# Moving a router's loads, biases, constants and tables off the path between attention and two expert layers

## The diff under test

- The small loads (modality ids, biases, layer 2's gate weights) are issued at the start of attention. VectorE builds a table of biases in attention, four steps before the end of its last round, in a buffer that is free by then, and adds it to the logits at attention's end.
- Both layers use one set of constants, the gather buffer and the `part` buffer included, built by GpSimd in layer 1 alone. Layer 1's first comparison waits for them; the two steps before it don't.
- The block of layer 1 ends without GpSimd's drain.
- The low parts of expert 0 in layer 1 are made behind the router's chain. Expert 1's first low part moves ahead of the second tile's input, and the job table from ahead of the tiles to behind expert 1's second low part.
- The gathers wait for the indices alone (`s_idx`); in layer 2 the table of experts of tiles is made behind the indices.

```diff
@@ -246,6 +251,12 @@
             load_qk(0, True, True)
             load_v(0, 0)
             load_gate()
+            modality, bias, gates = router
+            sp.dma_start(small.bs[:], bias.rearrange("(o m) e -> o m e", o=1).to_broadcast([C, 2, NE])).then_inc(s_in, 16)
+            sp.dma_start(small.mod[:], modality).then_inc(s_in, 16)
+            for i, w in enumerate(gates):
+                sp.dma_start(small.wg2[:, :, i * NE:(i + 1) * NE],
+                             w.rearrange("(k p) e -> p k e", p=128)).then_inc(s_in, 16)
...
@@ -593,8 +604,33 @@
                     dve.wait_ge(s_zd, states(u, n))
                     dve.tensor_tensor(Z[:, bl], Zd, Zt, ALU.add).then_inc(s_z, 1)
 
+                def token_bias():
+
+                    nonlocal link
+                    for i in range(2):
+                        dve.wait_ge(s_ks[i], 16 * (NST // 2) * NU)
...
+                    dve.wait_ge(s_in, 64)
...
+                    dve.tensor_copy(is_1, small.mod[:, :, 0]).then_inc(s_dve, 1)
+                    link += 1
+                    dve.wait_ge(s_dve, link)
+                    dve.tensor_scalar(is_0, is_1, -1.0, 1.0, ALU.mult, ALU.add)
+                    dve.tensor_tensor(other, in_1, of_1, ALU.mult).then_inc(s_dve, 1)
+                    link += 1
+                    dve.wait_ge(s_dve, link)
+                    dve.tensor_tensor(biases, in_0, of_0, ALU.mult).then_inc(s_dve, 1)
+                    link += 1
+                    dve.wait_ge(s_dve, link)
+                    dve.tensor_tensor(biases, biases, other, ALU.add).then_inc(s_dve, 1)
+                    link += 1
+                    dve.wait_ge(s_dve, link)
+
                 masked_scores(0)
                 for n in range(STEPS):
+                    if u + 1 == NU and n == STEPS - 4:
+                        token_bias()
                     if n + 1 < STEPS:
                         masked_scores(n + 1)
                     if n < STATE_STEPS:
@@ -607,6 +643,9 @@
                         turn_state(n)
                     if u + 1 < NU:
                         scan(dve, s_scan_v, 0, D, u + 1, links_at(n, 1))
+
+            dve.wait_ge(s_tf, NU * RING)
+            dve.tensor_tensor(L[:], L[:], biases, ALU.add)
...
-        ident = sb("ident", [128, 128])
-        tri = sb("tri", [P, P])
-        ones = sb("ones", [P, P])
-        io_e = sb("io_e", [P, NE])
-        io_lo = sb("io_lo", [P, 128])
-        io_t = sb("io_t", [P, NT])
-        io_128 = sb("io_128", [P, NJ])
-        seg = sb("seg", [P, NE, cols])
+        ident = shared.ident
+        tri, ones = shared.tri[0:P, 0:P], shared.ones[0:P, 0:P]
+        io_e, io_lo = shared.io_e[0:P], shared.io_lo[0:P]
+        io_t, io_128 = shared.io_t[0:P, 0:NT], shared.io_128[0:P, 0:NJ]
+        seg = shared.seg[layer - 1]
...
+        s_idx = sem("s_idx")
...
         if first:
             yT = room[:, KF + KD:KF + 2 * KD, :]
-            wg2 = sb("wg2", [128, KD, 2 * NE])
-            bs = sb("bs", [P, 2, NE])
-            mod = sb("mod", [P, cols, 2], I32)
+            wg2 = small.wg2
             zero = sb("zero", [128, DM])
             s_zero = sem("s_zero")
 
             s_ty, s_yt, s_lg, s_le, s_nz = [sem(n) for n in ("s_ty", "s_yt", "s_lg", "s_le", "s_nz")]
         else:
-            part = sb("part", [128, DM])
+            part = shared.part
             s_pg = sem("s_pg")
 
         GROUPS = [(c, min(c + 11, cols)) for c in range(0, cols, 11)]
 
-        block = ctx.enter_context(nc.Block())
+        block = ctx.enter_context(nc.Block(no_gpsimd_drain=first))
...
             if first:
-                sp.dma_start(bs[:], bias.rearrange("(o m) e -> o m e", o=1).to_broadcast([P, 2, NE])).then_inc(s_in, 16)
-                sp.dma_start(mod[:], modality).then_inc(s_in, 16)
-                for i, w in enumerate(gates):
-                    sp.dma_start(wg2[:, :, i * NE:(i + 1) * NE], w.rearrange("(k p) e -> p k e", p=128)).then_inc(s_in, 16)
-
-            if first:
-
-                sp.wait_ge(s_i0, 6)
+
+                sp.wait_ge(s_i0, 8)
                 sp.dma_start(blank.rearrange("(p j) d -> p j d", p=128),
                              zero[:].unsqueeze(1).to_broadcast([128, N // 128, DM])).then_inc(s_zero, 16)
             else:
...
         def _(g):
-            g.memset(ident[:], 0.0).then_inc(s_i0, 1)
-            g.memset(tri[:], 1.0).then_inc(s_i0, 1)
-            g.memset(ones[:], 1.0).then_inc(s_c, 1)
-            g.memset(seg[:], 1.0).then_inc(s_i0, 1)
...
             if first:
+                g.memset(shared.ident[:], 0.0).then_inc(s_i0, 1)
+                g.memset(shared.tri[:], 1.0).then_inc(s_i0, 1)
+                g.memset(shared.ones[:], 1.0).then_inc(s_c, 1)
+                for every in shared.seg:
...
 
                 g.iota(code[:, 0, :], [[P, cols]], base=1, channel_multiplier=1,
                        allow_small_or_imprecise_dtypes=True).then_inc(s_c, 1)
                 g.memset(NZ[:], 0.0).then_inc(s_i0, 1)
                 g.memset(zero[:], 0.0).then_inc(s_i0, 1)
-            else:
-                g.memset(part[:], 0.0).then_inc(s_i0, 1)
-            g.memset(xg[:], 0.0).then_inc(s_i0, 1)
-            g.wait_ge(s_i0, 6 if first else 5)
...
+                g.memset(shared.part[:], 0.0).then_inc(s_i0, 1)
+                g.memset(shared.xg[:], 0.0).then_inc(s_i0, 1)
+                g.wait_ge(s_i0, 8)
+                for every in shared.seg:
+                    g.memset(every[:, :, 0:1], 0.0).then_inc(s_c, 1)
+                g.affine_select(out=shared.ident[:], in_=shared.ident[:], compare_op=ALU.not_equal, fill=1.0, base=0,
...
+                g.affine_select(out=shared.tri[:], in_=shared.tri[:], compare_op=ALU.is_gt, fill=0.0, base=0,
...
-            g.wait_ge(s_tab, 1)
+            g.wait_ge(s_idx, 1)
             for t in range(3):
                 gather(t)
             for t in range(NT):
@@ -972,7 +1005,8 @@
 
         @block.tensor
         def _(pe):
-            pe.wait_ge(s_c, 9 if first else 8)
+            if first:
+                pe.wait_ge(s_c, 10)
             pe.wait_ge(s_pre, 1)
...
             if first:
-                first_split(0, 0)
-                first_split(0, 1)
-            dve.wait_ge(s_c, 9 if first else 8)
-            if first:
-                dve.wait_ge(s_in, 64)
-
-                step(dve.tensor_copy(ch[:, 0, :], mod[:, :, 0]))
-                step(dve.tensor_scalar(ch[:, 1, :], ch[:, 0, :], -1.0, 1.0, ALU.mult, ALU.add))
-                step(dve.tensor_tensor(tmp[:], over_e(ch[:, 1, :]), over_c(bs[:, 0, :]), ALU.mult))
-                step(dve.tensor_tensor(cand[:], over_e(ch[:, 0, :]), over_c(bs[:, 1, :]), ALU.mult))
-                step(dve.tensor_tensor(tmp[:], tmp[:], cand[:], ALU.add))
-                step(dve.tensor_tensor(tmp[:], L[:], tmp[:], ALU.add))
-                step(dve.tensor_reduce(ch[:, 2, :], tmp[:], AX.X, ALU.max))
-                step(dve.tensor_tensor(lgt[:], tmp[:], over_e(ch[:, 2, :]), ALU.subtract))
+                step(dve.tensor_reduce(ch[:, 2, :], L[:], AX.X, ALU.max))
+                step(dve.tensor_tensor(lgt[:], L[:], over_e(ch[:, 2, :]), ALU.subtract))
                 assert cnt[0] == ACT_AT[1]
-                first_of(tmp[:], ch[:, 2, :], oh[0][:])
+                dve.wait_ge(s_c, 10)
+                first_of(L[:], ch[:, 2, :], oh[0][:])
                 dve.nop().then_inc(s_pre, 1)
                 dve.wait_ge(s_act, 1)
                 step(dve.tensor_reduce(ch[:, 3, :], lgt[:], AX.X, ALU.add))
...
-            step(dve.tensor_tensor(tcmp[:, :, 0:NE - 1], tcmp[:, :, 0:NE - 1],
-                                   used[:, 1, 1:NE].unsqueeze(1).to_broadcast([P, NT, NE - 1]), ALU.mult))
-            step(dve.tensor_reduce(te[:, 3, :], tcmp[:, :, 0:NE - 1], AX.X, ALU.add))
...
+            def experts_of_tiles():
+
+                step(dve.tensor_tensor(tcmp[:, :, 0:NE - 1], tcmp[:, :, 0:NE - 1],
+                                       used[:, 1, 1:NE].unsqueeze(1).to_broadcast([P, NT, NE - 1]), ALU.mult))
...
+                step(dve.tensor_copy(usedi[:, 1, :], used[:, 1, :]))
+
+            if first:
+                experts_of_tiles()
...
             step(dve.tensor_copy(idx[:], sx[:, 0, :]))
+            dve.nop().then_inc(s_idx, 1)
+            if not first:
+                experts_of_tiles()
             dve.nop().then_inc(s_tab, 1)
 
-
-            step(dve.tensor_scalar(tau[:], sm[:, 1, 0:NL], 2.0, None, ALU.add))
-            step(dve.tensor_tensor(sm[:, 3, 0:NL], sm[:, 1, RW:NE], sm[:, 0, RW:NE], ALU.subtract))
...
-            dve.nop().then_inc(s_job, 1)
+            def jobs():
+
+                step(dve.tensor_scalar(tau[:], sm[:, 1, 0:NL], 2.0, None, ALU.add))
+                step(dve.tensor_tensor(sm[:, 3, 0:NL], sm[:, 1, RW:NE], sm[:, 0, RW:NE], ALU.subtract))
...
+                step(dve.tensor_copy(job[:, 1, :], jt[:, 2, :]))
```

(135 more changed lines are left out.)

## The program it belongs to

```python
# after attention: x is 3072 x 384
logits = x @ w_gate + modality_bias[modality_id]        # layer 1, two modalities
e_idx = np.argmax(logits, axis=1)
probs = np.exp(logits - logits.max(-1, keepdims=True)); probs /= probs.sum(-1, keepdims=True) + 1e-09
for e in range(8):
    mask = e_idx == e
    out[mask] = probs[mask, e][:, None] * (np.maximum(x[mask] @ w1[e], 0.0) @ w2[e])
# layer 2, on layer 1's out
noisy = x @ w_gate + np.log1p(np.exp(x @ w_noise)) * noise
top2 = np.argpartition(-noisy, 2, axis=1)[:, :2]        # weights: softmax over the two
for e in range(8):
    for k in range(2):
        mask = top2[:, k] == e
        out[mask] += top2_w[mask, k, None] * (np.maximum(x[mask] @ w1[e], 0.0) @ w2[e])
```

## Where the time went without the edit

| | us |
|---|---|
| median of 3 runs | 1609.94 |
| lowest, highest | 1608.23, 1611.08 |
| profiled execution: time | 1610.86 |
| profiled execution: span | 1609.0 |

### Its profile

The page is one execution under the profiler, slowest core; times in us unless marked ns, Lnnn a source line. Parts: engine busy times, 40 slices in busy tenths (PEclk is TensorE's granted clock), DMA queues, the critical chain, the costliest instruction groups (busy, mean ns, idle before and its releaser), DMA issues. The chain is left out here.

```text
span 1609.0 us, 26460 instructions
## 1 busy us (share of the span) xinstructions
PE 1280.2 (80%) x7793; PEld 1163.1 (72%) x7794; DVE 786.9 (49%) x1329; ACT 451.1 (28%) x851; POOL 461.7 (29%) x425
## 2 busy tenths in 40 slices
PE   0005899945789936999999972489999999999997
PEld 0003799943789925899999972469888888889996
DVE  7989688988322265522222243972424424242221
ACT  3007432137111141222323322222222222222221
POOL 2008421029100002332323211043434434243332
PEclk9999555559655557999999986789999999999999
DMA  6002473212573330211011023312232231311110
GB/s 239 0 0 82 145 245 75 58 42 86 162 207 74 71 126 28 81 40 36 31 40 39 16 82 121 118 45 97 98 136 97 93 128 57 126 59 61 51 49 1
DMA packets 105799, 134.40 MB, mean 84 GB/s; under 512 B 60647, under 2 KB 82878, under 8 KB 105233
## 3 DMA queue, kind: packets, MB, share of 16 engines
q1 hardware_dynamic: 90224, 95.83, 18.9%
q0 software_dynamic: 15520, 37.89, 7.4%
HBM read 100.66 MB, written 35.78 MB: 85 GB/s over the span
## 5 line engine op out<-in xcount | busy, mean ns | idle before, releaser
L1023 PE MATMUL G<-WH,hH 128*128 x688 | 239.9, 349 | 9.9 <-DVE hL L1378 9.9
L1007 PE MATMUL G<-WH,xH 128*128 x516 | 216.4, 419 | 27.3 <-DVE xL L1371 10.2
L1023 PE MATMUL G<-WLr,hH 128*128 x688 | 232.6, 338 | 0.0
L1023 PE MATMUL G<-WH,hL 128*128 x688 | 232.6, 338 | 0.0
L1007 PE MATMUL G<-WLr,xH 128*128 x516 | 207.8, 403 | 0.0
L1007 PE MATMUL G<-WH,xL 128*128 x516 | 207.4, 402 | 0.0
L1112 ACT ACTIVATE hH<-TH 128x512 fp32r<-128x512 f32 x172 | 93.5, 596 | 355.2 <-PE TH L1032 355.2
L1117 ACT ACTIVATE room<-G 128x512 f32<-128x512 f32 x172 | 103.0, 599 | 293.6 <-PE G L1007 293.6
L1371 DVE TENSOR_TENSOR xL<-TX,xH 128x384 fp32r<-128x384 f32 x86 | 47.8, 556 | 259.3 <-ACT xH L1107 258.5
L939 POOL DMA_INDIRECT xg<-x,idx x86 | 107.8, 1253 | 225.0 <-PE TX L994 113.1
L1023 PEld LDWEIGHTS G<-WH,hH 128*128 128x128 f32 x688 | 129.3, 188 | 11.8 <-issue 11.7
(11 more groups left out here) (235 smaller groups left out, 2254.9 us busy)
## 6 DMA issues: line engine op xcount, KB each, us to landing
WL<-in_moe_w_dram SPq DMA_DIRECT2D x26, 1536.0 KB, 6.6
k_scaled<-stage SPq DMA_DIRECT2D x32, 288.0 KB, 2.1
KN<-k_scaled SPq DMA_DIRECT2D x28, 288.0 KB, 3.8
WL<-in_a_re_dram SPq DMA_DIRECT2D x16, 288.0 KB, 4.7
WL<-in_a_im_dram SPq DMA_DIRECT2D x16, 288.0 KB, 5.6
WL<-in_q_dram SPq DMA_DIRECT2D x2, 2304.0 KB, 12.0
WL<-in_k_dram SPq DMA_DIRECT2D x2, 2304.0 KB, 14.4
V<-in_v_dram SPq DMA_DIRECT2D x32, 144.0 KB, 3.7
```

What stands on the lines that cost most here:

```text
L1007: m = pe.matmul(G1[j][:], x[:, k * 128:(k + 1) * 128], w[:, bass.ds(slot, 1), at], start=(n == 0), stop=(n == 3 * KD - 1))
L1023: m = pe.matmul(G2[:, 0:DM], x[:, k * 128:(k + 1) * 128], w[:, bass.ds(slot, 1), at], start=(n == 0), stop=(n == 3 * KF - 1))
```

## Forecast, written ahead of the run

The prediction saw TensorE waiting for serial chains of small VectorE steps in the router ahead of each expert layer. Gains of 8.6 + 3 + 8 + 5 = 24.6 us, less about 1 for contention, gave 1586 us, range 1580 to 1595.

## Measured

Change in run time: -1.5%.

| | before, us | after, us |
|---|---|---|
| median (4 runs each) | 1610.51 | 1585.60 |
| lowest, highest | 1608.23, 1613.94 | 1584.45, 1587.68 |
| span of the profiled execution | 1609.0 | 1585.6 |

The ratio of after to before is 0.9848, with a 95% interval of 0.9833 to 0.9864: 24.9 us less, faster by 1.5%.

A forecast was written before the change was run, and what follows sets the result against it.

The forecast's parts named there:

- the boundary: Between the two expert layers, last scatter to layer 2's first VectorE step: constants and part of the drain go, 8 us.
- TensorE's two idle stretches: One router ahead of each expert layer: TensorE waits for serial small VectorE steps; time cut there comes off the span.
- Head of layer 1's router: Layer 1's start: comparison with the best score waits only for constants, at 573.4 instead of 582.00, 8.6 us earlier.
- "Nothing lost": Behind layer 1's indices: a split replaces the job table under the first gather, counted as no loss.
- Expert 1's first low part ahead: Layer 1's second tile: its product, which waited 3.74 us for this part, finds it ready, 3 us gained.
- The constants: Between the layers: 2.8 us of constants ahead of VectorE's start at 988.82 go whole.
- about half: Between the layers: the drain's assumed share of the other 9.6 us, 5 us; scatter's landing and barrier stay.
- End of layer 2's router: After the index cast: 5.8 us of job table move back, may delay the third tile 0.8 us; 5 us net.
- Indices ahead of tables: Layer 2's end of the router: tables behind indices only start the gather earlier, which doesn't bind; no gain.
- The biases in attention free of charge: Attention: biases go into VectorE's idle time and the last addition under the last store; no cost counted.
- The way to a slower end: Displaced splits and job tables delay early tiles and expert loads; small loads hold up attention's first stores; slower: 0.02.

## Review

### Why the prediction was right in sum, and which of its terms were off

The prediction was 1586 us, and 1585.6 was measured, 24.9 us less than before; the two profiled spans differ by 23.4 us. The largest single cause is the boundary between the two expert layers, 10.4 of these 23.4 us; within it GpSimd's drain alone is worth 7.7 us, for with the drain put back alone the gap between the last scatter and layer 2's first step grew from 2.92 to 10.62 us. The remaining time came from TensorE's two idle stretches while the routers run, as forecast. That the sum came out within 0.4 us is luck: one term was 2.5 us too good, others 1.3 and 2.4 too small, and attention alone, with the same code, ended 4.9 us apart in two profiles.

- **Head of layer 1's router, put at 8.6 us: 8.7.** From layer 1's start to its indices the trace has 42.24 us before and 33.51 after, and the comparison with the best score, the first step that needs GpSimd's constants, comes right behind them, as forecast. With expert 0's low parts put back ahead of the chain 6.57 us of this were lost again. With the loads and biases put back instead 3.95 were lost: what they are worth depends on the other move. As long as 6.6 us of splits stood ahead of them, the loads were hidden and only six steps of 2.2 us counted; once the splits have left, the landing of the loads is exposed too.
- **"Nothing lost" when a split (the making of a low part, 3.36 us on VectorE) takes the job table's place under layer 1's first gather: wrong by 2.5 us.** This is the step that failed. The split was taken as work for VectorE alone, hidden under the gather. But it holds up the gather: GpSimd's issue, 1.25 us before, took 3.76 (606.30 to 610.06) beside the split that ended at 608.95, and the first product came 8.45 us behind the indices instead of 5.94. With the split removed from there the issue took 1.25 us and the product came 5.95 behind; with small steps of VectorE in its place the issue took 1.25 too. The sign was in the trace of before, where layer 2's second gather was issued beside a split that ran from 1049.28 to 1052.64:

```profile
1049.40 4.12 POOL L939 DMA_INDIRECT xg<-x,idx  x1 [3.82 <-PE TX L994]
```

- **Expert 1's first low part ahead, put at 3 us: 4.3.** TensorE's wait of 3.74 us for it, ahead of layer 1's second tile, shrank to one of 0.87 for the tile's input. The term was too small since behind the shorter idle time the clock was still up: the second tile's product ran at a granted clock of 1.00 instead of 0.71 and took 4.3 us instead of 5.8. The clock was 1.00 there in all seven profiles that have this order; with the first tile's part, which changes with the clock too, they gain 3.8 to 5.2 us. The old order was not tried alone.
- **The boundary, put at 8 us: 10.4.** The constants were right (2.8 forecast, 2.74 left by the two traces), the drain too small: 5 us were allowed as "about half" of a gap of 9.6, and with the drain put back alone the gap grew by 7.70. From the end of the scatter's issue to layer 2's first step, landing and barrier together, 1.9 us are left. The guess of one half had no row behind it; attention's end, with its barrier and its drain but with GpSimd idle for 16 us, had 1.73 us from the last ScalarE row to the next phase's first instruction, and that bounds what a barrier needs. Why the drain takes so long behind a scatter stays open.
- **End of layer 2's router, put at 5 us net: 4.7.** The four stretches from the start of layer 2 to its third tile give 2.41 + 2.99 + 0.47 - 1.14. With the job table put back ahead of the tiles the first product came 5.85 us later and the third tile's product got 1.15 of that back. Indices ahead of tables gain nothing by themselves, as forecast: with the job table back in its old place and the tables behind the indices, layer 2's first step to its first product took 65.0 us, and 64.5 before. The product's operand `xL` follows directly on the split (1029.50, split from 1026.22 for 3.36), with the gather long landed.
- **The biases in attention free of charge: yes, within what the traces can tell.** The steps stood in an idle stretch (the period of attention's loop stayed at 10.07 us). The last addition doesn't show either: from attention's last ScalarE row to layer 1 it was 1.73 us before, and 1.72 or 1.73 in five of the six profiles with the addition. The sixth, of after, had 2.25, but there the last row itself came early at a higher clock. Attention was 2.1 us longer in the profile of after, but the same program ended it 4.9 us sooner in another execution, and without loads and biases it still ended at 572.09. What goes with the difference is the granted clock from 410 to 420 us: 0.50 in the three profiles that ended attention latest, 0.90 to 1.00 in the five others, before included.
- **The way to a slower end, that displaced splits and tables delay the tiles by more than the routers give, did not happen.** Layer 1 from its third tile to its last scatter took 329.69 us before and 329.58 to 330.83 in the changed kernel and its variants: the displaced splits and tables cost no more than 1.1 us there, and single profiles of one kernel differ by as much.

By the terms: 8.7 - 2.5 + 4.3 + 10.4 + 4.7 = 25.6, attention -2.1, the long tile stretches -1.1 and +1.0, which gives 23.4, the difference of the two spans.

### What to carry to other kernels

When every phase ends in a barrier, look at the time from the last transfer to the next phase's first instruction: here 9.6 us, of which 7.7 went with the drain of GpSimd, whose last instruction was an indirect scatter. At attention's end, where the drain stays and GpSimd had long been idle, the whole gap was 1.73 us. When work is moved to where an engine "has time", look at what the others do at that moment: a long two-input VectorE instruction beside a GpSimd transfer made the critical gather 2.5 us late, and moving eight small steps in between gave 1.7 of it back. What a move is worth depends on what else is moved: the loads and biases were worth 2.2 us behind the splits and 3.95 without them.

### What the runs showed of the hardware

- An indirect transfer that GpSimd issued while a split ran (`WLr` from `WL` and `WH`, both inputs in SBUF, 3.36 us) stayed in issue until the split's end and about 1 us more: 3.76 us (ends 1.1 us behind the split), 4.12 us in the trace of before (ends 0.9 behind); 1.25 us without a split. This holds throughout both traces: all 18 such issues of before and all 16 of after that began more than 0.1 us into a split ended 0.87 us or more behind its end, and of the 231 and 232 that met no split none took over 1.28 us. With expert 0's splits back at the head of layer 1, two of GpSimd's steps that read and write a constant in SBUF were held as well, 3.21 and 3.40 us instead of 0.29. The Trainium skill, "SBUF — State Buffer", section "Who interferes with whom", says that a VectorE instruction with two SBUF inputs contends with a GpSimd instruction that reads SBUF, and that whoever comes first keeps the other out for the whole instruction. The traces agree, for the two steps on constants directly, and for the indirect transfers if their issue counts as a reader of its indices in SBUF, which is argued. The same section has it that `tensor_tensor` did not stall DMA in its probe; here one held up the issue of a gather by 2.5 us, and the measurement decides.
- GpSimd's drain at the end of a block cost 7.70 us behind the last indirect scatter (2.92 us from the scatter to the next block's first step without it, 10.62 with it).
- Attention ended between 566.75 and 571.95 us in six profiles with the same attention code, and at 572.09 in a seventh, without the loads and biases. In the three that ended last (571.65, 571.95, 572.09) the granted clock was 0.50 throughout 410 to 420 us; in the four others (566.75 to 569.95) it was 0.90 to 1.00 there. Differences of 2 us between whole times are below this; where the order of work was the same, the lengths of stages behind it repeated to 1.7 us or better, those of the two routers to 0.06.
